# A hidden layer turned by VectorE and a trip through DRAM, with the second product two tiles behind the first

**Profile.** One profiled execution on the slowest core, in us unless ns is written; L12 is line 12 of the kernel. 1 busy time (PEld: TensorE's weight loads), 2 busy tenths in 40 slices (PEclk: granted clock), 3 DMA queues, 4 the chain that ended last, 5 costly groups with the idle time before them and its releaser, 6 DMA issues. The chain is left out here.

```text
span 1294.6 us, 29674 instructions
## 1 busy us (share of the span) xinstructions
PE 1167.0 (90%) x8596; PEld 970.2 (75%) x8597; DVE 532.1 (41%) x865; ACT 379.5 (29%) x972; POOL 318.8 (25%) x380
## 2 busy tenths in 40 slices
PE   5788817999999999999999999975579999999996
PEld 4666616888888888888888888864468888888885
DVE  2454583433334143242342423314637214367561
ACT  4544341222232222222222322223322222222221
POOL 2100021223323232232232323320023122233331
PEclk9876658999999999999999999997689999999998
DMA  9887902433435243253353434327045213354530
GB/s 324 291 303 253 334 22 90 130 80 105 113 73 138 46 108 105 51 131 77 73 138 66 120 73 92 62 39 198 1 156 190 95 41 109 108 170 166 177 105 21
DMA packets 64509, 160.98 MB, mean 124 GB/s; under 512 B 7886, under 2 KB 20302, under 8 KB 64464
## 3 DMA queue, kind: packets, MB, share of 16 engines
q1 hardware_dynamic: 45360, 111.79, 26.0%
q0 software_dynamic: 18432, 48.51, 16.2%
q10 hardware_dynamic: 672, 0.05, 0.0%
HBM read 127.03 MB, written 34.08 MB: 124 GB/s over the span
## 5 line engine op out<-in xcount | busy, mean ns | idle before, releaser
L1063 PE MATMUL moe_ps_h<-weights,moe_x_hi 128*128 x640 | 258.6, 404 | 4.3 <-DVE moe_x_lo L1166 4.3
L1063 PE MATMUL moe_ps_y<-weights,moe_h_hi 128*128 x640 | 258.4, 404 | 4.2 <-DVE moe_h_lo L1172 4.2
L1065 PE MATMUL moe_ps_y<-weights,moe_h_lo 128*128 x640 | 251.8, 393 | 0.0
L1065 PE MATMUL moe_ps_h<-weights,moe_x_lo 128*128 x640 | 251.6, 393 | 0.0
L1064 PE MATMUL moe_ps_h<-weights,moe_x_hi 128*128 x640 | 251.5, 393 | 0.0
L1064 PE MATMUL moe_ps_y<-weights,moe_h_hi 128*128 x640 | 250.2, 391 | 0.0
L1172 DVE TENSOR_TENSOR moe_h_lo<-moe_ps_t,moe_h_hi 128x512 fp32r<-128x512 f32 x160 | 103.0, 685 | 279.3 <-ACT moe_h_hi L1138 279.3
L1128 ACT ACTIVATE moe_h<-moe_ps_h 128x512 f32<-128x512 f32 x160 | 95.6, 597 | 330.1 <-PE moe_ps_h L1065 330.1
L1146 ACT ACTIVATE moe_y<-moe_ps_y,routes_gate 128x512 f32<-128x512 f32 x80 | 55.0, 687 | 401.5 <-PE moe_ps_y L1065 401.5
L417 DVE TENSOR_TENSOR weights<-stage,weights (+1 forms) x128 | 156.9, 1226 | 20.7 <-DVE weights L415 20.4
L1063 PEld LDWEIGHTS moe_ps_h<-weights,moe_x_hi 128*128 128x128 f32 x640 | 121.7, 190 | 28.2 <-issue 5.5
(11 more groups left out here) (158 smaller groups left out, 1046.5 us busy)
## 6 DMA issues: line engine op xcount, KB each, us to landing
stage<-in_w SPq DMA_DIRECT2D x128, 512.0 KB, 3.6
k_sb<-in_k SPq DMA_DIRECT2D x24, 512.0 KB, 6.9
v_sb<-in_v SPq DMA_DIRECT2D x24, 512.0 KB, 4.7
x_d<-zero SPq DMA_DIRECT2D x26, 256.0 KB, 4.1
q_sb<-in_q SPq DMA_DIRECT2D x24, 256.0 KB, 5.5
x_d<-x_sb POOLq DMA_DIRECT2D x24, 256.0 KB, 6.2
g_x<-x_d SPq DMA_DIRECT2D x24, 256.0 KB, 5.2
moe_xg<-x_d,moe_from_row POOLq DMA_INDIRECT x84, 3.7
```

Of the source, the lines that this page charges most:

```text
L1063: pe.matmul(out, a_hi, b_hi, start=(i == 0), stop=False)
L1065: mm = pe.matmul(out, a_lo, b_hi, start=False, stop=(i == len(parts) - 1))
```

**Old kernel.**

| what | value |
|---|---|
| measured time, median of 3 | 1298.72 us (1297.44 to 1300.03) |
| profiled execution, its own time | 1296.37 us |
| span of its trace | 1294.6 us |
| TensorE matmul busy | 1167.0 us (90%) |
| VectorE busy | 532.1 us (41%) |
| ScalarE busy | 379.5 us (29%) |
| GpSimd busy | 318.8 us (25%) |
| bytes moved | 160.98 MB, 124 GB/s |
| tiles of the two layers (scatter operations) | 53 and 27 |

**Task.**

```python
# x: [3072, 512] from attention
logits = x @ w_gate; noise_scale = np.log1p(np.exp(x @ w_noise))
top2 = np.argpartition(-(logits + noise_scale * noise), 2, axis=1)[:, :2]
for e in range(E):                       # layer 1
    for k in range(2):
        mask = top2[:, k] == e
        h = np.maximum(x[mask] @ w1[e], 0.0)
        out[mask] += top2_w[mask, k, None] * (h @ w2[e])
...
for e in range(E):                       # layer 2, one expert a token
    mask = expert_idx == e
    h = np.maximum(x[mask] @ w1[e], 0.0)
    out[mask] = gate_w[mask, None] * (h @ w2[e])
```

**Patch.** Relu no longer stands between the first product and the turning. VectorE turns each 32x32 block of h out of PSUM into `h_turned`. ScalarE's queue stores that tile to a DRAM tensor `h_d` ("park"), and reads it back in four transfers ("fetch"), so that block rows and block columns change places. Relu is applied while the high and the low parts are taken. The rows of w2 are laid out on the host in the order in which h then lies. The `ps_t` buffer and TensorE's eight turning matmuls go, and the second product runs two tiles behind the first. The tables that pace the splitting of the weights are made for that lag.

```diff
+QB, QR = 4, 32
 class Routes:
-        self.count = sb("count", [P, 1], I32)
+        self.full = sb("full", [P, 1], I32)
 def route(...):
-                tt(ends[:, :, :], over_tiles(cum[:, :], J + 2), tiles, ALU.is_le)
+                tt(ends[:, :, :], over_tiles(cum[:, :], J + 2), tiles, ALU.is_lt)
                 ...
+                step(dve.scalar_tensor_tensor(out=need[:, :], in0=ex[:, 2:J + 2], scalar=float(DC - NCHUNK),
+                                              in1=ex[:, 0:J], op0=ALU.add, op1=ALU.max))
+                ts(need[:, :], need[:, :], float(NCHUNK), ALU.add, float(last_piece), ALU.min)
+
+                step(dve.scalar_tensor_tensor(out=room[:, :], in0=ex[:, 0:J], scalar=float(DC),
+                                              in1=ex[:, 2:J + 2], op0=ALU.add, op1=ALU.min))
+                ts(room[:, :], room[:, :], float(2 * NCHUNK), ALU.add, float(last_piece), ALU.min)
                 ...
 def experts(...):
-        h = sb("h", [P, F])
+        h_turned = sb("h_turned", [P, QB, FC, QR])
+        h_moved = sb("h_moved", [P, QB, FC, QR])
-        ps_t = psum("ps_t", [P, 2, 4, P])
 # gpsimd: gather runs one tile further ahead of scatter
-                    pool.wait_ge(s("xt_done"), t + 3)
+                    pool.wait_ge(s("xt_done"), t + 4)
                     pool.nop(nofuse=True)
-                    gather(t + 3)
+                    gather(t + 4)
                     scatter(t)
 # tensor
-                    pe.wait_ge(s("h_ready"), t + 1)
+                    pe.wait_ge(s("turned"), t * 2 + 2)
-                def h_transposes(t):
-                    ...
-                with pe.Fori(0, n - 1) as t:
+                first_product(1)
+                x_transposes(2)
+                with pe.Fori(1, m + 1) as t:
                     first_product(t + 1)
                     x_transposes(t + 2)
-                    second_product(t)
-                    h_transposes(t + 1)
-                second_product(n - 1)
+                    second_product(t - 1)
+                second_product(m)
+                second_product(m + 1)
 # scalar
-                def relu(t):
-                    ...
+                def park(t):
+                    act.wait_ge(s("turned"), t * 2 + 4)
+                    if not (isinstance(t, int) and t == 0):
+                        act.wait_ge(s("moved"), t * (16 * QB))
+                    act.dma_start(h_d, h_turned[:, :, :, :].rearrange("p b c q -> p (b c q)"))\
+                       .then_inc(s("parked"), 16)
+
+                def fetch(t):
+                    act.wait_ge(s("parked"), t * 16 + 16)
+                    if not (isinstance(t, int) and t == 0):
+                        act.wait_ge(s("h_split"), t)
+                    for b in range(QB):
+                        act.dma_start(h_moved[b * QR:(b + 1) * QR, :, :, :].rearrange("p a c q -> p a (c q)"),
+                                      h_blocks[b]).then_inc(s("moved"), 16)
                 def high_h(t):
-                    for k in range(2):
-                        act.wait_ge(s("ht_done"), t * 2 + (k + 1 + 1))
-                        act.activation(h_hi[:, 4 * k:4 * k + 4, :], ps_t[:, k, :, :], ACT.Copy)\
-                           .then_inc(s("h_high"), 1)
+                    act.wait_ge(s("l2_done"), t + 1)
+                    act.wait_ge(s("moved"), t * (16 * QB) + 16 * QB)
+                    act.nop(nofuse=True)
+                    act.activation(h_hi[:, :, :].rearrange("p c (a q) -> p c a q", a=QB),
+                                   h_moved[:, :, :, :].rearrange("p a c q -> p c a q"), ACT.Relu)\
+                       .then_inc(s("h_high"), 1)
+                h_blocks = h_d.rearrange("(a p) (b r) -> b p a r", a=QB, b=QB)
-                with act.Fori(0, n - 1) as t:
-                    relu(t + 1)
+                with act.Fori(1, m + 1) as t:
                     high_x(t + 2)
-                    weigh(t)
-                    high_h(t + 1)
+                    park(t + 1)
+                    high_h(t)
+                    weigh(t - 1)
+                    fetch(t + 1)
 # vector
+                def turn(t):
+                    if not (isinstance(t, int) and t == 0):
+                        dve.wait_ge(s("parked"), t * 16)
+                    for f in range(2):
+                        dve.wait_ge(s("l1_done"), t * 2 + (f + 1))
+                        dve.nop(nofuse=True)
+                        dve.transpose(h_turned[:, 2 * f:2 * f + 2, :, :].rearrange("p b c q -> p (b c q)"),
+                                      ps_h[:, f, :]).then_inc(s("turned"), 1)
                 def low_h(t):
-                    for k in range(2):
-                        dve.wait_ge(s("h_high"), t * 2 + (k + 1))
-                        a = dve.tensor_tensor(h_lo[:, 4 * k:4 * k + 4, :], ps_t[:, k, :, :],
-                                              h_hi[:, 4 * k:4 * k + 4, :].bitcast(F32), ALU.subtract)
-                    a.then_inc(s("h_split"), 1)
+                    dve.wait_ge(s("h_high"), t + 1)
+                    for a in range(QB):
+                        cols = slice(a * QR, (a + 1) * QR)
+                        last = dve.scalar_tensor_tensor(out=h_lo[:, :, cols], in0=h_moved[:, a, :, :], scalar=0.0,
+                                                        in1=h_hi[:, :, cols].bitcast(F32), op0=ALU.max,
+                                                        op1=ALU.subtract)
+                    last.then_inc(s("h_split"), 1)
-                with dve.Fori(0, n - 1) as t:
+                with dve.Fori(1, m + 1) as t:
                     ...
                     splits(before, middle)
+                    turn(t + 1)
                     low_x(t + 2)
                     splits(middle, after)
-                    low_h(t + 1)
+                    low_h(t)
 # the host's layout of w2
-        second = w2.reshape(E, FC // 2, 2, P, DM).transpose(0, 1, 3, 2, 4).reshape(E, FC // 2, P, F)
+        second = w2.reshape(E, QB, FC // 2, 2, QR, DM).transpose(0, 2, 1, 4, 3, 5).reshape(E, FC // 2, P, F)
```

More of the change, by code:

```diff
@@ L730, in route @@
         ex = sb("ex", [P, J + 2])
-        need = sb("need", [P, J + 1])
-        room = sb("room", [P, J + 1])
+        need = sb("need", [P, J])
+        room = sb("room", [P, J])
         steady = sb("steady", [P, J])
@@ L908, in _ @@
-                ts(room[:, :], need[:, :], float(2 * NCHUNK + first_piece), ALU.add, float(last_piece), ALU.min)
-                step(dve.tensor_tensor_scan(out=after[:, 1:J + 1], data0=steady[:, :], data1=room[:, 0:J],
+                ts(ex[:, :], ex[:, :], float(NCHUNK), ALU.mult, float(first_piece), ALU.add)
+                dve.tensor_copy(routes.piece[:, :], ex[:, 1:J + 1])
+                step(dve.scalar_tensor_tensor(out=need[:, :], in0=ex[:, 2:J + 2], scalar=float(DC - NCHUNK),
+                                              in1=ex[:, 0:J], op0=ALU.add, op1=ALU.max))
@@ L911, in _ @@
+                ts(need[:, :], need[:, :], float(NCHUNK), ALU.add, float(last_piece), ALU.min)
+                step(dve.scalar_tensor_tensor(out=room[:, :], in0=ex[:, 0:J], scalar=float(DC),
+                                              in1=ex[:, 2:J + 2], op0=ALU.add, op1=ALU.min))
+                ts(room[:, :], room[:, :], float(2 * NCHUNK), ALU.add, float(last_piece), ALU.min)
+                step(dve.tensor_tensor_scan(out=after[:, 1:J + 1], data0=steady[:, :], data1=room[:, :],
                                             initial=float(first_piece + NCHUNK), op0=ALU.add, op1=ALU.min))
-                step(dve.scalar_tensor_tensor(out=after[:, 1:J + 1], in0=need[:, 1:J + 1],
-                                              scalar=float(NCHUNK + first_piece), in1=after[:, 1:J + 1],
-                                              op0=ALU.add, op1=ALU.max))
+                tt(after[:, 1:J + 1], after[:, 1:J + 1], need[:, :], ALU.max)
@@ L915, in _ @@
                 dve.tensor_copy(routes.before[:, :], after[:, :])
-                step(dve.scalar_tensor_tensor(out=room[:, 0:J], in0=after[:, 0:J], scalar=float(rate // 2),
+                step(dve.scalar_tensor_tensor(out=room[:, :], in0=after[:, 0:J], scalar=float(rate // 2),
                                               in1=after[:, 1:J + 1], op0=ALU.add, op1=ALU.min))
-                dve.scalar_tensor_tensor(out=routes.middle[:, :], in0=need[:, 0:J],
-                                         scalar=float(NCHUNK + first_piece), in1=room[:, 0:J],
-                                         op0=ALU.add, op1=ALU.max)
@@ L922, in _ @@
-                dve.tensor_copy(routes.count[:, :], cum[:, E - 1:E])
+                tt(routes.middle[:, :], need[:, :], room[:, :], ALU.max)
+                dve.tensor_scalar(routes.full[:, :], cum[:, E - 1:E], -2.0, None, ALU.add)
                 for i in range(NH, KT - BY_ACT):
@@ L929, in _, with experts @@
                 step(dve.tensor_copy(routes.gate[:, :], ps_t[:, 1, :]))
```

(110 more changed lines are left out.)

**After the run.** New time over old: 0.9693, so faster.

The changed kernel took 1258.66 us (median of four, 1255.97 to 1261.41) against 1298.37 us for the kernel before: ratio 0.9693, 95% interval 0.9664 to 0.9722, so 39.7 us or 3.1% faster. The forecast was 1244 us. The profiled execution is the slowest of the four, 1261.41 us, with a span of 1259.6 us.

What follows compares the result with a forecast made beforehand. The prediction took TensorE to set the pace in the expert loops, with everything else fitting beside it. Its terms summed as 1298.7 - 63 + 8 = about 1244 us, range 1234 to 1268.

Steps and rivals of the forecast that it cites:

- 63 us gained: Expert loops: removing eight turning matmuls at 0.79 us on 80 tiles saves 63 us, if the gap between products closes completely.
- 8 us given back: About 4 us for the first and last tiles of the layers, plus another 4 us for stalls and imperfect closing.
- The eight matmuls cost 0.79 us a tile: TensorE, steady tile: the turning matmuls of h between two products, from 614.18 to 614.97, cost 0.79 us.
- The turn costs VectorE what an ordinary pass from PSUM does, 0.69 us: VectorE, two 32x32 turns a tile: each estimated at the 0.69 us of a 128x512 operation that reads PSUM.
- The trip fits behind the two tiles: DRAM store and reads of h: 10 to 12 us expected, hidden in the two products' lag of more than 20 us.
- Starts and ends cost about 4 us in all: Each layer's last tile waits for its halves, its first for its turns: about 2 us a layer more, 4 in all.
- about one such wait more a layer: At each layer's end, the last tile waits for its whole high and low halves with nothing beside them.
- Stalls and imperfect closing cost 4 us: Expert loops: stalls at changes of expert and imperfect closing of the gaps between products cost another 4 us.
- The bound named in the forecast: VectorE needs some 6.5 us of 11.5; only bursts of four weight pieces near experts with few tiles, 11.2 us, come close.

**Why the forecast was right in direction and 15 us too low.**

**The main cause of the faster time is that TensorE no longer turns h: eight matmuls less in every tile of a loop in which TensorE sets the pace.** A steady tile went from 12.27 to 11.37 us on 80 tiles, 72.6 us. With eight matmuls of the same size put back into the changed kernel and nothing else altered, the tile was 12.28 us again and the kernel took 1320.1 us against 1258.7.

The forecast's sum was 63 us gained less 8 us given back. Measured in the traces: 72.6 us gained, 34.1 given back inside the expert layers and 3.4 outside them, 35.0 us in the spans; the medians differ by 39.7 us. The range of 1234 to 1268 us held partly by luck: two terms were too small, on opposite sides. With the gain of 63 us that it counted in place of 72.6, the measured time would have been 1268.3 us.

- *The eight matmuls cost 0.79 us a tile.* Too small by 0.11. That was the stretch from their start to the next product's. The first matmul behind the turning ones also held the next one back: before, the next started 0.32 us after it, and in the changed kernel, where first product follows second directly, 0.23 us.
- *The turn costs VectorE what an ordinary pass from PSUM does, 0.69 us.* Right: 0.70 us. The Trainium skill says on the page "VectorE: DVE Perf Modes", in the section "The three transpose paths", that VectorE turns only independent 32x32 blocks. The kernel is written for that, with the trip through DRAM to move the blocks; no run here tries a turn without it.
- *The trip fits behind the two tiles.* Right in the steady tile, where the high half waits for the end of the product before it and not for the reads. Not everywhere: from 1100 to 1200 us five of nine high halves waited for the reads, and at the end of layer 1 one did, for about 1 us. With a lag of one tile, in the one order of the queues that was tried, the trip is exposed: 17.0 us a tile on average and 1679 us. That run, a single one, shows that the lag is needed for this order of work; whether another order could do with one tile was not tried.
- *Starts and ends cost about 4 us in all.* This is the term that failed: they cost 24.7 us (11.5 at the starts, 13.2 at the ends, from the traces). At a start the second and the third first product now follow each other with only the split of x between them and wait 2.5 and 1.8 us for it (the first of them because that split stands behind the turn of h on VectorE and the issue of the store on ScalarE); at an end two second products, not one, wait 3.1 to 4.0 us for a high half of 1.06 and a low half of 1.43 us, the longest also for the reads of h. The forecast counted about one such wait more a layer, without what follows it: behind six of the eight waits TensorE's granted clock stood at 1.2 GHz for a part of the next product (a mean of 0.66 and 0.50 in 5 us stretches), and 24 matmuls took 7 to 8 us in place of 5.4. With turning matmuls of a constant in the waits, which shorten none, the clock stayed at 1.00 and the time fell by 7.9 us to 1250.8. Most of the 7.9 us are thus the clock, and so is up to a third of the 24.7; a little of them is a product that was slow in the kernel before too and a wait for the reads that came out shorter in that trace. The Trainium skill, on the page "TensorE: Matmul & The Clock Gate", section "What's actually happening", calls the throttled state the default from which activity releases the array. These two traces agree: 0.66 and 0.50 with the waits idle, 1.00 with matmuls in them.
- *Stalls and imperfect closing cost 4 us.* 9.4 us in the trace, 7.9 of it in layer 2. The bound named in the forecast was the right one, VectorE with four weight pieces in a tile, but its 11.2 us left out what stands between the operations: a wait of about 1 us that the profile gives no releaser for, and a piece takes 2.00 us from start to start, not 1.94. Such a tile takes VectorE 12.2 to 12.4 us, also with the DRAM trip cut to a quarter. With the second operation of each split made shorter most of that run of tiles went. Yet the trip has a part too: with a quarter of it the slow tiles near the start of layer 2 went. Each of the two halved layer 2's excess in the one trace it has (3.9 and 3.6 us, where the changed kernel had 7.9 and the one with filled waits 8.4), and neither moved the median beyond its interval (1256.9 and 1258.4 us). How the 9.4 us divide between them, and what a few waits of up to 1 us with no releaser are, stays open.
- *Not in the forecast:* 3.4 us outside the layers. In the traces of the experiments layer 1 starts at 209.4 to 215.7 us, with the same code before it but for small parts of the routing; the difference of 3.7 us there (208.8 and 212.5) lies within that scatter and is not ascribed to the change.

**What to carry to other kernels.**

Where one engine is busy in every microsecond, price what is taken off it from start to start over a whole period, with what the first operation behind it loses; put the same work back to prove it. A longer software pipeline pays its depth at every start and end of the loop: count the waits there one by one, as rows with a duration, and add what TensorE's clock does behind each. And when the pacing engine gets shorter, add up the next queue for its fullest tile, hand-overs included: here VectorE's 12.2 to 12.4 us stood out against 11.37, and with the eight matmuls put back (12.28 us) no tile was longer than the others.

**What was not expected of the hardware.**

- Behind six of eight waits of 1.8 to 4.0 us between products that are otherwise dense, TensorE's granted clock fell (0.66 and 0.50 in 5 us stretches); behind one of 3.06 us and one of 1.80 us it did not. Matmuls of no use in the waits kept it at 1.00, and the kernel took 7.9 us less.
- The first matmul behind turning matmuls of 32-bit data held its successor to 0.32 us in place of 0.23, behind the turning of h and of x alike.
- Moving 84 MB more through DMA, at a mean share of 0.63 to 0.68 of the engines in the steady stretch against 0.34 to 0.43 before, left the steady tile of 11.37 us untouched; in the busiest stretch (1100 to 1200 us, share 0.85) the reads of h took 4.5 us to land in place of 2.9, and five of nine high halves waited for them.
